# Experts' first layer of a mixture of experts: rows as 128 + 128 + 64, the 64-row parts as two row tiles at once

## What was changed

The 320 rows of `w1` are taken as 128 + 128 + 64 (`KF` = 2 full pieces and a tail of `ODD_TAIL` = 64 rows) in place of 112 + 96 + 112. In `w1_sb` the tail's rows for the first column half lie on partitions 0 to 63, those for the second half on partitions 64 to 127. So that the tail of x is there on both halves of the partitions too, `x_dram` has 384 columns: the last 64 columns of x stand there twice, which takes a second store for each tile, and a gather brings 384 columns.

In the new function `tails(b, u)` the tails of both column halves are multiplied, each in two quarters of 256 columns: matmuls on partitions 0 to 63 and 64 to 127 alternate and write to two banks. They open the sums; `first_layer` adds its four matmuls of 128 rows. The tails of two blocks are done in a row. Their weights are copied by VectorE to `tail_sb` (within `admit`). The hidden tiles alternate between `ps_a` and `ps_lr`, and `xT` has two buffers. The order on TensorE is for a pair of blocks:

`turn_hidden(b)`, `tails(b + 1)`, `tails(b + 2)`, `first_layer(b + 1)`, `second_layer(b)`, `turn_hidden(b + 1)`, `turn_block(b + 3)`, `first_layer(b + 2)`, `turn_block(b + 4)`, `second_layer(b + 1)`.

`w1` is now loaded in four transfers for an expert, and `LATE` is 2 in place of 3. The diff, cut to its core:

```diff
+KF = DM // P
+TAIL = KF * P
+ODD_TAIL = DM - TAIL
+DG = DM + ODD_TAIL
+QUART = HALF // 2
+W1_TILE = 2 * KF + 1
-LATE = 3
+LATE = 2
...
-        w1_sb = place("w1_sb", [P, E, 3, F])
+        w1_sb = place("w1_sb", [P, E, W1_TILE, HALF])
+        tail_sb = place("tail_sb", [P, 2, HALF])
...
-        xg = place("xg", [P, 2, DM])
-        xT = place("xT", [P, 3, P])
+        xg = place("xg", [P, 2, DG])
+        xT = place("xT", [P, 2, KF + 1, P])
...
-                for k, (k0, kn) in enumerate(KT):
-                    sp.dma_start(w1_sb[0:kn, e, k], w1[e, k0:k0 + kn]).then_inc(w1_in[e], 16)
+                for k in range(KF):
+                    sp.dma_start(w1_sb[:, e, 2 * k:2 * k + 2],
+                                 w1[e, k * P:(k + 1) * P].rearrange("p (a n) -> p a n", a=2)
+                                 ).then_inc(w1_in[e], 16)
+                for n in range(2):
+                    sp.dma_start(w1_sb[ODD_TAIL * n:ODD_TAIL * (n + 1), e, 2 * KF],
+                                 w1[e, TAIL:DM, n * HALF:(n + 1) * HALF]).then_inc(w1_in[e], 16)
...
-                sp.dma_start(x_dram[ds(t * P, P)], x_sb[:, u]).then_inc(x_out[u], 16)
+                sp.dma_start(x_dram[ds(t * P, P), 0:DM], x_sb[:, u]).then_inc(x_out[u], 16)
+                sp.dma_start(x_dram[ds(t * P, P), DM:DG], x_sb[:, u, TAIL:DM]).then_inc(x_out[u], 16)
...
-                    act.activation(h_sb[:, n * HALF:(n + 1) * HALF], ps_a[:, n], ACT.Relu).then_inc(b_relu, 1)
+                    act.activation(h_sb[:, n * HALF:(n + 1) * HALF], ps_hidden[u][:, n], ACT.Relu
+                                   ).then_inc(b_relu, 1)
...
+            def copy_block(b, u):
+                dve.wait_ge(b_turned, done(b))
+                dve.tensor_copy(xT[:, u], ps_t[:, 0:3 * P].rearrange("p (k s) -> p k s", s=P)
+                                ).then_inc(b_xT, 1)
...
-            def admit(b):
+            def admit(b, u):
...
-                dve.sem_inc(expert_here, 1)
+                dve.wait_ge(b_tails, done(b - R))
+                tail = w1_sb[:, ds(e, 1), 2 * KF]
+                dve.tensor_copy(tail_sb[:, u], tail.rearrange("p o n -> p (o n)")).then_inc(expert_here, 1)
...
+            admit(2, 0)
+            dve.wait_ge(b_hidden, 2 + R)
+            copy_block(2, 0)
+            with dve.Fori(0, (NBLK - 3) // 2) as i:
+                b = i * 2
+                copy_hT(b, b_hturned, b_hT)
+                admit(b + 3, 1)
+                admit(b + 4, 0)
+                copy_hT(b + 1, b_hturned, b_hT)
+
+                dve.wait_ge(b_hidden, 2 * (b + 1) + 2 + R)
+                copy_block(b + 3, 1)
+                dve.wait_ge(b_hidden, 2 * (b + 2) + 2 + R)
+                copy_block(b + 4, 0)
...
-                turn_rows(xg[:, u], b_turned)
+                for k in range(KF + 1):
+                    last = pe.transpose(ps_t[:, k * P:(k + 1) * P], xg[:, u, k * P:(k + 1) * P], ident[:])
+                last.then_inc(b_turned, 1)
...
+            def tails(b, u):
+
                 pe.wait_ge(expert_here, done(b))
                 pe.wait_ge(b_xT, done(b))
+                for q in range(2):
+                    for n in range(2):
+                        rows = slice(ODD_TAIL * n, ODD_TAIL * (n + 1))
+                        last = pe.matmul(ps_hidden[u][:, n, q * QUART:(q + 1) * QUART], xT[rows, u, KF],
+                                         tail_sb[rows, u, q * QUART:(q + 1) * QUART], start=(q == 0), stop=False)
+                last.then_inc(b_tails, 1)
+
+            def first_layer(b, u):
+
+                e = expert_of(b)
                 for n in range(2):
-                    for k, (k0, kn) in enumerate(KT):
-                        w = w1_sb[0:kn, ds(e, 1), k, n * HALF:(n + 1) * HALF]
-                        last = pe.matmul(ps_a[:, n], xT[0:kn, k], w.rearrange("p o n -> p (o n)"),
-                                         start=(k == 0), stop=(k == 2))
+                    for k in range(KF):
+                        w = w1_sb[:, ds(e, 1), 2 * k + n]
+                        last = pe.matmul(ps_hidden[u][:, n], xT[:, u, k], w.rearrange("p o n -> p (o n)"),
+                                         start=False, stop=(k == KF - 1))
                     last.then_inc(b_hidden, 1)
...
             turn_block(0, 0, 0)
-            first_layer(0)
+            tails(0, 0)
+            first_layer(0, 0)
             turn_block(1, 1, 0)
+            turn_block(2, 0, 1)
             with pe.Fori(0, (NBLK - 3) // 2) as i:
...
+                turn_hidden(b, b_relu, b_hT, b_hturned)
+                tails(b + 1, 1)
+                tails(b + 2, 0)
+                first_layer(b + 1, 1)
+                second_layer(b)
+                turn_hidden(b + 1, b_relu, b_hT, b_hturned)
+                turn_block(b + 3, 1, i + 1)
+                first_layer(b + 2, 0)
+                turn_block(b + 4, 0, i + 2)
+                second_layer(b + 1)
```

More of the change, by code:

```diff
@@ L246, in build @@
         b_xT = sem("b_xT")
+        b_tails = sem("b_tails")
         b_hidden = sem("b_hidden")
@@ L290, in _ @@
         def _(sp):
-            for s in (*x_out, *y_out, *s_out):
+            for s in (*y_out, *s_out):
                 sp.sem_inc(s, 16)
+            for s in x_out:
+                sp.sem_inc(s, 32)
             sp.dma_start(f_row[:], gates[0]).then_inc(gates_in, 16)
@@ L557, in copy_y @@
                 act.dma_start(y_dram[ds(b * P, P)], y_sb[:, u]).then_inc(y_out[u], 16)
[L559 removed]
+            relu(0, 0)
             with act.Fori(0, (NBLK - 1) // 2) as i:
[L561 removed]
+                relu(i * 2 + 1, 1)
                 copy_y(i * 2, 0, i)
[L563 removed]
+                relu(i * 2 + 2, 0)
                 copy_y(i * 2 + 1, 1, i)
@@ L822, in _, with copy_xT @@
             dve.sem_inc(table_ready, 1)
-            def copy_xT(b, turned, ready):
-                dve.wait_ge(turned, done(b))
-                dve.tensor_copy(xT[0:KR], ps_t[0:KR, 0:3 * P].rearrange("p (k s) -> p k s", s=P)
+            def copy_block(b, u):
+                dve.wait_ge(b_turned, done(b))
+                dve.tensor_copy(xT[:, u], ps_t[:, 0:3 * P].rearrange("p (k s) -> p k s", s=P)
+                                ).then_inc(b_xT, 1)
+            def copy_xT(t, turned, ready):
+                dve.wait_ge(turned, done(t))
+                dve.tensor_copy(xT[0:KR, 0], ps_t[0:KR, 0:3 * P].rearrange("p (k s) -> p k s", s=P)
                                 ).then_inc(ready, 1)
@@ L834, in copy_hT @@
                                     ps_b[:, n].rearrange("p (k s) -> p k s", s=P)).then_inc(ready, 1)
-            def admit(b):
+            def admit(b, u):
                 e = dve.value_load(block_expert[0:1, ds(b, 1)], min_val=0, max_val=E - 1)
                 dve.wait_ge(expert_ready, e + 1)
-                dve.sem_inc(expert_here, 1)
[L842 to L850, removed]
+                dve.wait_ge(b_tails, done(b - R))
+                tail = w1_sb[:, ds(e, 1), 2 * KF]
+                dve.tensor_copy(tail_sb[:, u], tail.rearrange("p o n -> p (o n)")).then_inc(expert_here, 1)
+            admit(0, 0)
+            copy_block(0, 0)
+            admit(1, 1)
+            copy_block(1, 1)
+            admit(2, 0)
[11 more added lines that the diff above has]
+                copy_block(b + 4, 0)
+            for b in range(NBLK - 3, NBLK):
+                copy_hT(b, b_hturned, b_hT)
             def combine(t, u):
@@ L1088, in _ @@
             turn_block(0, 0, 0)
-            first_layer(0)
+            tails(0, 0)
+            first_layer(0, 0)
             turn_block(1, 1, 0)
+            turn_block(2, 0, 1)
             with pe.Fori(0, (NBLK - 3) // 2) as i:
-                for u in range(2):
-                    b = i * 2 + u
-                    turn_hidden(b, b_relu, b_hT, b_hturned)
-                    first_layer(b + 1)
-                    turn_block(b + 2, u, i + 1)
-                    second_layer(b)
+                b = i * 2
+                turn_hidden(b, b_relu, b_hT, b_hturned)
[8 more added lines that the diff above has]
+                second_layer(b + 1)
             turn_hidden(NBLK - 3, b_relu, b_hT, b_hturned)
-            first_layer(NBLK - 2)
-            turn_block(NBLK - 1, 0, (NBLK - 1) // 2)
+            tails(NBLK - 2, 1)
+            tails(NBLK - 1, 0)
+            first_layer(NBLK - 2, 1)
             second_layer(NBLK - 3)
             turn_hidden(NBLK - 2, b_relu, b_hT, b_hturned)
-            first_layer(NBLK - 1)
+            first_layer(NBLK - 1, 0)
             second_layer(NBLK - 2)
@@ L1118, in in_layer @@
                     for k, (k0, kn) in enumerate(KT):
-                        last = pe.matmul(ps_hidden[u][:, n], xT[0:kn, k], win_sb[0:kn, k, n * HALF:(n + 1) * HALF],
+                        last = pe.matmul(ps_hidden[u][:, n], xT[0:kn, 0, k], win_sb[0:kn, k, n * HALF:(n + 1) * HALF],
                                          start=(k == 0), stop=(k == 2))
```

25 lines of the change are left out of this document (12 added, 13 removed).

## What the kernel has to compute

```python
def _moe_ref(x, w_gate, w_noise, noise, w1, w2):
    # x (1536, 320), w1 (8, 320, 1024), w2 (8, 1024, 320)
    noisy_logits = x @ w_gate + np.log1p(np.exp(x @ w_noise)) * noise
    top2 = np.argpartition(-noisy_logits, 2, axis=1)[:, :2]
    ...
    for e in range(E):
        for k in range(2):
            mask = top2[:, k] == e
            h = np.maximum(x[mask] @ w1[e], 0.0)
            out[mask] += top2_w[mask, k, None] * (h @ w2[e])
```

## The kernel as it stood

| | |
|---|---|
| runs | 599.53 us median of 3 (599.22 to 600.95) |
| profiled execution | 599.62 us, span from first to last instruction 597.9 us |
| TensorE | busy 93% of the span, mean granted clock 0.98 |
| VectorE, ScalarE, GpSimd | 37%, 23%, 17% |
| the expert stage | from about 118 to 452 us |

### Its profile

How to read it: one execution, slowest core, us unless ns; L and a number is a source line. 1 busy time by engine, 2 the same in 40 slices (tenths; PEclk the granted TensorE clock), 3 DMA queues, 4 the chain that set the end, 5 groups by cost and what they waited for, 6 DMA issues and landing times.

```text
span 597.9 us, 8530 instructions
## 1 busy us (share of the span) xinstructions
PE 556.6 (93%) x2611; PEld 362.5 (61%) x2612; DVE 219.5 (37%) x471; ACT 135.1 (23%) x283; POOL 100.0 (17%) x121
## 2 busy tenths in 40 slices
PE   3699992599999999999999999999998999999996
PEld 2689992456565565655656556565557456565554
DVE  6199886612112121121211212112111665556643
ACT  3445542011111111111111111111111223323222
POOL 2444430210010100101001010010003321312100
PEclk9999996599999999999999999999999999999999
DMA  5957734567777710110101101011044111111100
GB/s 167 289 172 244 246 107 129 169 197 214 208 240 230 227 39 27 33 33 22 41 25 33 33 22 40 26 33 33 11 112 153 34 55 33 55 44 44 34 18 26
DMA packets 29843, 58.27 MB, mean 97 GB/s; under 512 B 3680, under 2 KB 20032, under 8 KB 29696
## 3 DMA queue, kind: packets, MB, share of 16 engines
q1 hardware_dynamic: 21920, 41.88, 23.1%
q0 software_dynamic: 2640, 9.01, 5.6%
q10 hardware_dynamic: 5264, 7.12, 3.5%
HBM read 48.95 MB, written 9.06 MB: 97 GB/s over the span
## 4 chain that ended last, share of the span: by engine, by line
PE 91%; DVE 5%; issue 1%; DMA 1%; ACT 1%; SPq 0%; DVEq 0%
PE ps_a L1063 27%; PE ps_y L1084 22%; PE ps_y L1127 8%; PE ps_a L1119 5%; PE ps_lr L1119 5%; PE ps_b L1073 4%; PE ps_y L1013 4%; PE ps_t L1044 2%; PE ps_a L986 2%; PE ps_lr L943 2%; PE ps_b L995 2%; PE ps_b L1136 2%; PE ps_lr L971 2%; DMA kvo_sb<-kvo 1%; PE ps_t L963 1%
## 5 line engine op out<-in xcount | busy, mean ns | idle before, releaser
L1063 PE MATMUL ps_a<-w_sb,xT 112*128 x372 | 165.2, 592 | 1.3 <-DVEq L840 0.8
L1084 PE MATMUL ps_y<-w_sb,hT 128*128 x496 | 138.7, 433 | 0.6 <-DVE hT L833 0.6
L1063 PEld LDWEIGHTS ps_a<-w_sb,xT 112*128 112x128 f32 x372 | 68.0, 190 | 76.4 <-issue 76.4
L1084 PEld LDWEIGHTS ps_y<-w_sb,hT 128*128 128x128 f32 x496 | 91.9, 190 | 35.7 <-issue 1.3
L833 DVE COPY hT<-ps_b 128x512 f32<-128x512 f32 x86 | 55.4, 686 | 158.0 <-PE ps_b L1073 130.5
L827 DVE COPY xT<-ps_t 112x384 f32<-112x384 f32 x43 | 23.9, 556 | 149.2 <-PE ps_t L1044 149.2
L455 POOL DMA_INDIRECT xg<-x_dram,token_idx x31 | 29.5, 952 | 272.5 <-PE ps_t L1044 267.5
L549 ACT ACTIVATE h_sb<-ps_a 128x512 f32<-128x512 f32 x62 | 37.0, 597 | 165.9 <-PE ps_a L1063 165.9
L1127 PE MATMUL ps_y<-wout_sb,hT 128*128 128x320 f32 x192 | 53.9, 433 | 1.9 <-DVE hT L833 1.9
L1127 PEld LDWEIGHTS ps_y<-wout_sb,hT 128*128 128x128 f32 x192 | 35.6, 190 | 16.1 <-DVE hT L833 2.4
L555 ACT COPY y_sb<-ps_y 128x320 f32<-128x320 f32 x31 | 13.2, 426 | 127.8 <-PE ps_y L1084 127.8
(11 more groups left out here) (155 smaller groups left out, 450.2 us busy)
## 6 DMA issues: line engine op xcount, KB each, us to landing
w_sb<-w SPq DMA_DIRECT2D x8, 1280.0 KB, 6.4
w_sb<-w SPq DMA_DIRECT2D x16, 448.0 KB, 5.4
mb_sb<-m_dram SPq DMA_DIRECT2D x12, 512.0 KB
y_dram<-y_sb ACTq DMA_DIRECT2D x31, 160.0 KB, 1.8
kvo_sb<-kvo SPq DMA_DIRECT2D x12, 324.0 KB
qk_sb<-qk SPq DMA_DIRECT2D x24, 160.0 KB
w_sb<-w SPq DMA_DIRECT2D x8, 384.0 KB, 5.3
gate_o<-og ACTq DMA_DIRECT2D x1, 1920.0 KB, 7.7
```

What stands on the lines that cost most here:

```text
L1063: last = pe.matmul(ps_a[:, n], xT[0:kn, k], w.rearrange("p o n -> p (o n)"), start=(k == 0), stop=(k == 2))
L1084: last = pe.matmul(ps_y[:, 0:DM], hT[:, k], w.rearrange("p o n -> p (o n)"), start=(k == 0), stop=(k == FT - 1))
```

## Expected

TensorE's streaming was taken as the bound, 10.67 us a block. 29 first layers lose 49.9 us, 14 groups of tails cost 29.7: gain 20.2, with the start 20.3; 599.6 - 20.3 = 579.3 us, range 576.0 to 584.0.

## Timing with the edit

The kernel now needs 2.9% less time.

The changed kernel takes 583.29 us (median of 4 runs, 581.51 to 585.09) against 600.24 us (4 runs, 599.22 to 601.48): a ratio of 0.9711, 95% interval 0.9682 to 0.974. It is faster by 17 us; 579.3 us was forecast, with 576.0 to 584.0 as the range. The profiled execution took 582.91 us, its span 581.2.

The account below looks back on a forecast made before the run.

Parts of the forecast that it names:

- Four records gone for each block: Expert first layer: 8 records remain of 12, 4 x 0.430 = 1.72 us gone for each block.
- pairs that start together: Tails on rows 0 to 63 and 64 to 127 overlap: 8 slots x 0.215 = 1.72 us for two blocks.
- a change of mode: Added around each group of tails on TensorE: taken as 0.40 us, bounds 0.2 and 0.7 us.
- no idle time in the loop: Expert stage: 0.0 idle on TensorE before the first layer, 10.01 us for a block.
- the second layer 14.25 us after the first turned block: Start of the expert stage: second layer of block 0 at 132.4 us, 0.1 us sooner than before.
- The tail copy on VectorE: Tails' weights, 128x512 from SBUF to SBUF: bounds 0.3 and 0.7 us, nothing on the path.
- (c): Rival: 64-row pairs do not overlap, 6.4 us slower than before, 606.0 us; chance 0.04.
- (a): Rival: tail pairs run one pass apart, 9 slots for 8, 3.4 us, 582.7 us; chance 0.05.
- (b): Rival: TensorE's sequencer falls behind at the first layer, 0.49 us a group, 7.8 us, 587.1 us; chance 0.06, whole or in part.
- (d): Rival: VectorE or a transfer late in the loop, 0.5 us a block, 15 us, 594.6 us; chance 0.03 with others.
- I put all of this at 0, at most 0.5 us: Before the expert stage: second store of x, expert 0's weight DMAs and six experts sent ahead cost 0, at most 0.5 us.
- behind the last first layer nothing changes: After the last expert first layer: next weights' loads and gathers of y keep their distance to it, 0 us.

Follow-up runs that it names:

- the one-tile kernel: The changed kernel with all four matmuls of a block's tails on rows 0 to 63: 609.89 us, ratio 1.0158.

## Looking back

### Why the prediction was right, and what it missed

The terms of the sum held, one by one. Four records gone for each block and 0.430 us each; pairs that start together and 8 slots of 0.215 for two blocks (shown by the one-tile kernel, 1.72 us a group); a change of mode of 0.40 us (2.13 us a group; 20.41 against 20.01 us for a pair); no idle time in the loop; the second layer 14.25 us after the first turned block, against the 14.1 worked out by the clock. (Without the slow transposes it is 13.9, as in three other profiles of changed kernels. The gather of block 2, given 6 us to land, came 0.2 to 0.35 us late in three profiles.) The tail copy on VectorE, for which no row stood, takes 0.43 us, inside 0.3 to 0.7, and hides. The expert stage gave 20.5 us for 20.2.

The rivals: (c), no overlap, was priced at 6.4 us over the kernel before; the one-tile kernel took 5.8 us more than the kernel before from the first turned block to the end of the stage (339.59 against 333.82 us). Its median was 9.9 us over its 599.95, the rest being losses outside the stage, and 26.6 us over the changed kernel where 27 was worked out. (a), one pass apart, did not come, and its premise does not hold. (b), a late sequencer, would stand as idle time before L1113, and there is 0.0. (d) did not come; its price was added up wrongly, 579.3 and 15 being 594.3 and not 594.6, which moves nothing.

What was missed is 3.6 us of the profiled execution, in two sentences. "I put all of this at 0, at most 0.5 us", for what lies before the stage: it came to 1.8 us, 1.0 of it the spread of the first stage and 0.8 the moment at which TensorE's clock rises, which differs from profile to profile with the change and without it. And "behind the last first layer nothing changes": the instructions are the same, but the first matmuls of the dense block ran partly at the lower clock, which cost 1.7 us here and came in five of eight profiles; another 0.3 us there was waiting. I had read the clock as given, since the page of the kernel before has a 9 in every slice of the second half:

```profile
PEclk9999996599999999999999999999999999999999
```

I had not looked at how long TensorE waits at the two seams between stages, and whether the clock holds there with little to spare. The medians (583.29 and 582.93) agree with such losses. They lie 0.7 and 1.1 us inside the upper edge of the range. The width of the range had been drawn for the price of a change of mode, which came out as taken; that it also took in 3.6 us lost elsewhere was luck.

### What to carry to other kernels

Where a sum runs over 2.5 times 128 rows, the half piece can be one of two row tiles that run side by side: price it as half of its columns plus what a stretch in that mode costs (0.40 us here), read that price from any such matmuls in the trace, and put stretches together where buffers allow. Look for an operation of the same kind elsewhere in the profile before calling a cost unknown: the score matmuls of the first stage gave both the overlap and the price of the mode. And when a stage that TensorE fills is counted to a tenth of a microsecond, what is left to be wrong are the seams: look there for the clock, and compare runs by stage before blaming the edit.

### What the runs showed of the hardware

- A row tile does not wait for its turn: with both matmuls of one tile ahead of the other tile's in the program, they still started together, and a group took 2.03 us for 1.93.
- Leaving or entering the 64-row mode cost about 0.20 us each (0.40 for both), whether the stretch had 4 or 8 slots, and whether the slots had 256 or 512 columns (1.93 and 1.92 us for a group without the entry).
- Two waits of 1.62 to 2.03 us in all, with three transposes between, were followed in five of seven profiles by a fall of TensorE's clock to 1.2 GHz, which cost 1.7 us in four of them; with 1.55 us or less it was not seen in three, nor with the waits filled in four.
- The clock's rise ahead of the expert stage came at a different moment in each profile: the same 12 idle matmuls took 4.2 to 5.3 us, whatever the kernel.
